# Turning gathered token rows in 32x32 squares on the vector engine instead of on TensorE, in the second expert stage

### Which function is being tuned?

```
def _moe2_ref(x, w_gate, w1, w2):          # N = 20224, D = 256, E = 8, F = 1024
    logits = x @ w_gate
    expert_idx = np.argmax(logits, axis=1)
    gate_w = softmax(logits)[np.arange(N), expert_idx]
    for e in range(E):
        mask = expert_idx == e
        h = np.maximum(x[mask] @ w1[e], 0.0)
        out[mask] = gate_w[mask, None] * (h @ w2[e])
```

### Which lines change?

The four `pe.transpose` of a block are gone, and with them the PSUM banks `tP`. VectorE turns the rows itself: 16 transposes for each block, each taking 32 partitions by 128 elements of `xg` (four 32x32 squares) and writing them to the partition group they belong to in a new SBUF tile `xT`. They are issued four at a time, behind `low(3)`, `low(4)`, `low(5)` and `low(6)`; the first four wait for the gather. ScalarE copies the meta columns of the gathered rows after `relu(3)` instead of after `relu(7)`. The rounding to `xh` and the subtraction to `xl` read `xT` in place of `tP`. The next gather waits for the sixteenth transpose.

```diff
-        tP = [ps(f"tP{d}", [P, CH])[:, 0:C2] for d in range(DH)]
+        xT = sb("xT", [P, DH, C2])
...
             def gather(i):
-                pool.wait_ge(x_turned, DH * i)
+                pool.wait_ge(x_turned, i)
...
-            def bring_half(i, d):
-
-                for k in range(T2):
-                    t = pe.transpose(tP[d][:, k * P:(k + 1) * P], xg[:, k, d * P:(d + 1) * P], c.ident[:])
-                t.then_inc(x_turned, 1)
...
                 for f in range(lag, FC):
                     down(i, b, f - lag)
                     up(i, b, f)
-                pe.wait_ge(gathered, 16 * T2 * (i + 2))
-                for d in range(DH):
-                    bring_half(i + 1, d)
                 for f in range(FC - lag, FC):
                     down(i, b, f)
...
             def high_half(i, d):
-                act.wait_ge(x_turned, DH * i + d + 1)
-                act.copy(xh[:, d, :], tP[d]).then_inc(xh_ready, 1)
+                act.wait_ge(x_turned, i + 1)
+                act.copy(xh[:, d, :], xT[:, d, :]).then_inc(xh_ready, 1)
...
                     relu(i, f)
-                    if f == 4:
+                    if f == 3:
+                        keep_meta(i + 1)
+                    elif f == 4:
                         gates(i)
-                keep_meta(i + 1)
...
+            def turn(i, b):
+                into = slice(b * SQ, (b + 1) * SQ)
+                if b == 0:
+                    dve.wait_ge(gathered, 16 * T2 * (i + 1))
+                for a in range(P // SQ):
+                    at = slice(a * SQ, (a + 1) * SQ)
+                    tokens_of = xT[into, :, :].rearrange("p d (k q) -> p k d q", k=T2)[:, :, :, at]
+                    rows_of = xg[at, :, 0:D].rearrange("p k (d q) -> p k d q", d=DH)[:, :, :, into]
+                    t = dve.transpose(tokens_of, rows_of)
+                if b == P // SQ - 1:
+                    t.then_inc(x_turned, 1)
+
             def low_half(i, d):
+                dve.wait_ge(x_turned, i + 1)
                 dve.wait_ge(xh_ready, DH * i + d + 1)
-                dve.tensor_tensor(xl[:, d, :], tP[d], xh[:, d, :].bitcast(F32), ALU.subtract).then_inc(xl_ready, 1)
+                dve.tensor_tensor(xl[:, d, :], xT[:, d, :], xh[:, d, :].bitcast(F32), ALU.subtract).then_inc(xl_ready, 1)
...
                 for f in range(FC):
                     low(i, f)
+                    if 3 <= f < 3 + P // SQ:
+                        turn(i + 1, f - 3)
                 for d in range(DH):
                     low_half(i + 1, d)
```

More of the change, by code:

```diff
@@ L70 @@
 GROUP = 20
+SQ = 32
 TILES = SLOTS // P
@@ L1834, in _ @@
             pe.sem_inc(h_used, AHEAD)
-            pe.sem_inc(x_turned, DH)
             with pe.Fori(0, E // 2) as pair:
@@ L1911, in _ @@
             dve.sem_inc(xl_ready, DH)
+            dve.sem_inc(x_turned, 1)
             total_blocks = all_blocks(dve)
```

### What does the profiler show before the change?

The page is one execution under the profiler, slowest core; times in us unless marked ns, Lnnn a source line. Parts: engine busy times, 40 slices in busy tenths (PEclk is TensorE's granted clock), DMA queues, the critical chain, the costliest instruction groups (busy, mean ns, idle before and its releaser), DMA issues. The chain is left out here.

```text
span 2377.3 us, 51805 instructions
## 1 busy us (share of the span) xinstructions
PE 2253.9 (95%) x18040; PEld 2115.2 (89%) x18041; DVE 1387.3 (58%) x3385; ACT 817.8 (34%) x2027; POOL 949.1 (40%) x1035
## 2 busy tenths in 40 slices
PE   7884599999999999999999979999999999999999
PEld 7883589889898988989898869999999999999998
DVE  8887777776777777677744443333343333333333
ACT  4440224242232424223333223333333333333333
POOL 5651133333333333333333353535353535335333
PEclk9996699999999999999999989999999999999999
DMA  7894102121211212121221131122121211211111
GB/s 271 289 322 165 54 28 74 43 72 45 73 37 36 74 43 73 45 70 39 78 74 45 45 112 45 48 74 78 42 76 45 78 45 44 80 45 43 42 45 42
DMA packets 86191, 182.95 MB, mean 77 GB/s; under 512 B 14318, under 2 KB 50929, under 8 KB 86066
## 3 DMA queue, kind: packets, MB, share of 16 engines
q0 software_dynamic: 31872, 85.58, 11.5%
q1 hardware_dynamic: 40722, 82.34, 9.9%
q10 hardware_dynamic: 13472, 13.37, 2.0%
HBM read 118.94 MB, written 64.13 MB: 77 GB/s over the span
## 5 line engine op out<-in xcount | busy, mean ns | idle before, releaser
L1893 DVE SCALAR_TENSOR_TENSOR m_hl<-m_hP,m_hh 128x256 fp32r<-128x256 f32 x664 | 281.9, 425 | 518.7 <-ACT m_hh L1853 518.7
L1853 ACT ACTIVATE m_hh<-m_hP 128x256 fp32r<-128x256 f32 x664 | 254.9, 384 | 501.3 <-PE m_hP L1806 500.6
L1113 ACT ACTIVATE m_hh<-m_hP 128x512 fp32r<-128x512 f32 (+1 forms) x320 | 189.8, 593 | 600.5 <-PE m_hP L976 599.4
L837 POOL DMA_INDIRECT y_rows<-spare,m_dest x164 | 177.9, 1085 | 521.6 <-DVE m_dest L1456 473.1
L1416 DVE SCALAR_TENSOR_TENSOR m_hl<-m_hP,m_hh 128x512 fp32r<-128x512 f32 (+1 forms) x320 | 218.3, 682 | 272.8 <-ACT m_hh L1113 269.7
L827 POOL DMA_INDIRECT spare<-h_rows,m_idx x164 | 194.9, 1189 | 57.3 <-issue 37.5
L1745 POOL DMA_INDIRECT xg<-y_rows,m_idx x168 | 165.5, 985 | 101.6 <-POOL m_idx L1741 70.7
L1756 POOL DMA_INDIRECT out_dram<-m_rows,m_dest x166 | 168.2, 1013 | 50.6 <-issue 50.3
L1741 POOL COPY m_idx<-rows_i 128x2 int32 (+1 forms) x84 | 15.3, 183 | 389.3 <-ACT m_meta L1857 360.6
L1806 PE MATMUL m_hP<-xh,w_0h 128*128 128x256 f32 x656 | 131.7, 282 | 6.5 <-issue 6.5
L1817 PE MATMUL m_yP<-w_1h,m_hh 128*128 128x256 f32 x672 | 137.3, 286 | 0.0
(11 more groups left out here) (306 smaller groups left out, 5701.6 us busy)
## 6 DMA issues: line engine op xcount, KB each, us to landing
spare<-in_moe_w_dram SPq DMA_DIRECT2D x32, 1024.0 KB, 6.7
f_in<-in_f_logit_dram SPq DMA_DIRECT2D x39, 512.0 KB, 4.5
x_in<-in_x_dram SPq DMA_DIRECT2D x39, 512.0 KB, 5.3
h_rows<-rows ACTq DMA_DIRECT2D x25, 512.0 KB, 4.5
h_rows<-spare SPq DMA_DIRECT2D x14, 512.0 KB, 6.2
xg<-y_rows,m_idx POOLq DMA_INDIRECT x168
out_dram<-m_rows,m_dest POOLq DMA_INDIRECT x166, 2.5
spare<-h_rows,m_idx POOLq DMA_INDIRECT x164
```

What stands on the lines that cost most here:

```text
L837: pool.indirect_dma_start(dst[:, :], bass.IndirectOffsetOnAxis(ap=dest[:, k:k + 1].bitcast(U32), axis=0), rows[(i - 1) % 2][:, k, 0:ROW].b ...
L1113: act.activation(hh[f % 2][:, tokens(i)], hP[f % 2][:, tokens(i)], ACT.Relu).then_inc(hh_ready, 1)
L1853: act.activation(hh[f % AHEAD][:], hP[f % AHEAD], ACT.Relu).then_inc(hh_ready, 1)
L1893: dve.scalar_tensor_tensor(out=hl[f % AHEAD][:], in0=hP[f % AHEAD], scalar=0.0, in1=hh[f % AHEAD][:].bitcast(F32), op0=ALU.max, op1=ALU.su ...
```

### How long did it take before?

| | before |
|---|---|
| time, median of 3 | 2378.95 us (2378.61 to 2379.13) |
| profiled execution, its own time | 2379.07 us |
| span of its profile | 2377.3 us |
| TensorE busy | 2253.9 us (95%) |
| VectorE busy | 1387.3 us (58%) |
| ScalarE busy | 817.8 us (34%) |
| GpSimd busy | 949.1 us (40%) |
| granted TensorE clock, mean | 0.976 |

### What was expected?

TensorE was taken to bound the second expert stage. Its removed transposes (-30 us), late gathers (+21) and smaller waits (+4) summed to -5 us: 2374 us, range 2358 to 2402.

### Faster or slower?

Slower: a run takes 3.5% more time than it did.

| | before | after |
|---|---|---|
| time, median | 2379.04 us | 2461.63 us (2461.14 to 2465.44) |
| ratio to before | | 1.0351 (1.0333 to 1.0369) |
| profiled execution, its own time | 2379.07 us | 2465.44 us |
| span of its profile | 2377.3 us | 2463.7 us |
| TensorE busy | 2253.9 us (95%) | 2261.6 us (92%) |

A forecast was written before the change was run, and what follows sets the result against it.

The forecast's parts named there:

- the price of a transpose in a row of four: VectorE, four chunks of a block: transposes back to back at 0.21 us, four about 0.85 us, fitting beside `low` in 1.42 us.
- The way to the other side: VectorE: transposes at the full 0.283 us, chunk 1.56 us, 0.56 us behind in four chunks; about 2395 us; slower overall 0.34.
- the rival: The prediction's slower case: each VectorE transpose takes 0.283 us, four and `low` 1.56 us; about 2395 us; slower overall 0.34.
- The gain: TensorE, second expert stage: four transposes removed from each of 83 blocks, 0.36 us a block, 30 us off the path.
- The late gathers: Blocks where experts change: VectorE waits for rows behind `low(3)`, delaying `low(4)` to `low(7)`; 3.5 us at six changes, 21 us.
- Smaller waits: Weight split and gather running beside a busier VectorE: some 4 us more.

### Why was the prediction wrong?

Here `low` is VectorE's instruction that makes the low part of one of the eight hidden chunks of a block, `xl` its two subtractions for the next block's input, and the steady block is the median distance from one finished block to the next.

- **The main cause.** The four transposes of a turn do not overlap on VectorE, because each reads from another partition group (32 partitions) than the one before it. Their starts lie 0.32 us apart; with the four of a turn kept to one group they lie 0.21 us apart, and the kernel takes 2381.3 us in place of 2461.6. That is 80 us of the 82.6 us lost. (The four of a turn then also read the very same elements. But the hold shows where nothing is read twice, too: with each transpose writing the group that it reads, so that every turn begins at group 0 as `low` does, the first transpose of the last three turns comes 0.12 us sooner, the steady block falls from 12.30 to 11.90 us, and the kernel took 2431.3 us.)
- **The step that failed** is the price of a transpose in a row of four. The prediction put it at 0.21 us, 0.85 us for four, as an estimate from a single VectorE instruction of 283 ns; no row of two such neighbours stood behind it. So `low` and four transposes were to fit into a chunk of 1.42 us with 0.15 us to spare, and steady blocks were to cost nothing. Four took 1.26 us, and three of the four chunks 1.72 to 1.75 us. The 0.21 us turned out to hold for neighbours in one group; what was missing is that the order of the loop changes the group at every instruction. The Trainium skill gives a rule for that on the page "VectorE: DVE Perf Modes", section "Two Vector instructions with no wait between them", as a model: an instruction whose input starts in another quadrant (group of 32 partitions) than the last one read from the same memory, or whose output starts in another than the last one written there, is held until all earlier ones have finished. The traces agree for the input: 0.32 against 0.21 us between the transposes of a turn. They agree for the output: from `low` to a transpose that also reads group 0, 0.34 us where it writes group 0 and 0.46 us where it writes another.
- **The price of one transpose that does not overlap** was in reach. The nearest row, 283 ns for an instruction on 128 elements, was close to the 302 ns measured. The Trainium skill, on the same page, section "The TRN2 errata — SBUF-src ops pay a fixed extra latency per instruction", gives (N + 151)/0.96 ns for an fp32 `tensor_tensor`; for N = 128 that is an estimate of 291 ns. A transpose is another instruction, but the 302 ns of this trace agree within 4%.
- **The way to the other side was named, and priced too low.** The prediction gave 2395 us for transposes that take the full 0.283 us: VectorE falls behind in four chunks, by more than the 0.37 us that `xl` has to spare. That VectorE falls behind was right. But the rival had a chunk at 1.56 us, and the four measured 1.58, 1.72, 1.73 and 1.75 us: the hold in front of three of the four turns, 0.12 us each, was not in it. And the room was smaller, and elsewhere: TensorE waited 71.8 us for `low`, 5.9 us for `xl`. The four chunks are 1.13 us longer than at TensorE's pace of 1.41 us, and the steady block is 12.30 us where, with half of the transposes left out, it is 11.30; so about 0.13 us was to spare, an estimate from these numbers. Past that limit each hundredth of a microsecond on a transpose counts 16 times a block and 83 times in all, 13 us.
- **The gain was right in kind, a little small.** The prediction had 0.36 us a block for TensorE's transposes, 30 us. With half of VectorE's transposes left out, or the four of a turn in one group, the steady block falls from 11.73 to 11.30 us: 0.43 us, 36 us in 83 blocks.
- **The late gathers: the mechanism was right, the match of the number in part luck.** The prediction had 21 us at six changes of expert, because VectorE now needs the rows behind `low(3)` and holds up `low(4)` to `low(7)`. The six blocks grew by 20.8 us beyond the steady block. With the transposes reading a constant tile, no wait for the gather on VectorE, and ScalarE's copy of the meta columns back at its old place, 20 us of them went away, and the kernel took 2436.7 us: a real loss, but a quarter of the whole. The prediction had worked out its 21 us for transposes that overlap, though, and there, with the four of a turn in one group, the six blocks grew by 28.0 us. In that run the turn of these blocks began 10.1 to 10.9 us after the block before was finished, with the change itself 8.4 to 9.1; why the rows came later was not tested.
- **Smaller waits** were put at 4 us; the other long blocks took 16.4 us more beyond the median. 7 of these fell on the seven blocks that are the first of a new expert, and they stayed when the wait for the gather was taken out; 6 of the 16.4 went with it. The rest was not taken apart.

So even without the main cause the change brings nothing: with transposes that overlap the kernel takes 2381.3 us, ratio 1.0009 (1.0000 to 1.0019). The 36 us that TensorE saves are given back: six late gathers take 33.8 us beyond the steady block, against 5.8 before, and the other long blocks 16.9 against 6.6.

### What carries over to other kernels?

Before work is moved to an engine that looks half idle, add it up in the chunk where it will stand, and price each instruction with its neighbours: here short VectorE transposes that walk over the partition groups ran one after the other, 0.32 us apart, and overlapped, 0.21 us apart, when they stayed in one. An engine that runs in order also carries its waits along, so a transfer that was early enough for one place in the block may be late for an earlier one, and everything behind the wait pays. If an engine's work just fits into the period of the bottleneck, a mistake of a tenth of a microsecond in the price is multiplied by all of its repetitions: here 16 transposes in each of 83 blocks.

### What did the runs show that was not expected?

- A change of partition group between VectorE instructions costs about 0.1 us each: 0.32 against 0.21 us between starts, with the same transposes of 32x128 fp32. Writing to another group than was read costs next to nothing further: 1.24 us for four that each write the group they read, 1.23 to 1.26 us for four that cross.
- The subtraction for `xl` was always 0.41 to 0.43 us before, when one input lay in PSUM. Now both lie in SBUF; the median is 0.42 us, but it took up to 1.58 us. The two lines below (VectorE, then GpSimd, after) stand at the same time, GpSimd's subtraction running to 1649.78 us. That the two disturb each other was not tested by itself.

```profile
1648.88 1.51 DVE L1894 TENSOR_TENSOR xl<-m_xT,xh 128x256 fp32r<-128x256 f32 x2
```

```profile
1644.76 5.02 POOL L554 TENSOR_TENSOR w_1l<-spare,w_1h 128x512 fp32r<-128x512 f32 x4
```
